# An attention and mixer kernel on one core: low parts reordered on VectorE and ScalarE around the second mixer's down stages, and some of its additions made in 896-column passes

## The diff under test

- `rise` and `fall`, last up group of a round: ScalarE makes the high of M1's tile 4 at M5, right behind that of tile 3, and that of tile 5 at M3 ahead of a relu; VectorE makes the lows of tiles 3, 4 and 5 together at M3, ahead of the part's low and of the add of M3's product.
- `rise`, first group of round two: VectorE makes the low of M3's part at M6, ahead of B22's lows, and none at M7.
- `fall`, round one, M4: T2 is formed one tile a step at steps 3, 4 and 5 (`sum_next_tile`) in place of three tiles after step 3.
- `add_fallen`: at M7 the two adds of `chain` to the lower quarters become one pass over 896 columns, with `chain` broadcast over the two halves; at M5 the two adds of the product to the right quarters likewise, with the PSUM bank broadcast. `FALL_ADDS` follows.

```diff
--- before.py
+++ after.py
@@ -78,7 +78,7 @@
 UP_BANKS = ((2, 3, 4, 5, 0, 1), (5, 0, 1, 6, 7, 2))
 FALL_BANKS = ((6, 7, 2, 3, 4, 5, 0, 1), (3, 4, 5, 0, 1, 6, 7, 2))
 RELU_OF = {M1: (0, 0), M2: (1, 0), M5: (0, 1), M3: (1, 1)}
-FALL_ADDS = {M1: 1, M2: 1, M6: 2, M7: 3, M4: 1, M5: 2, M3: 1}
+FALL_ADDS = {M1: 1, M2: 1, M6: 2, M7: 2, M4: 1, M5: 1, M3: 1}
 
 
 def part_of(s, g, m):
@@ -1129,13 +1129,14 @@
                         relu(s, g, M2)
                     elif m == M5:
                         relu(s, g, M4)
-                    elif m == M3:
+                    if g == C_PAIRS - 1 and m not in (M1, M2):
+                        seven_to_hi(s, M1, M_ORDER.index(m) - 2 + int(m == M3))
+                    if g == C_PAIRS - 1 and m == M5:
+                        seven_to_hi(s, M1, 4)
+                    if m == M3:
                         relu(s, g, M5)
-                    if g == C_PAIRS - 1 and m not in (M1, M2):
-                        seven_to_hi(s, M1, M_ORDER.index(m) - 2)
 
             def fall(s):
-                seven_to_hi(s, M1, C_PAIRS - 1)
                 relu(s, C_PAIRS - 1, M3)
                 for m in M_ORDER:
                     for step in range(2 * D_PAIRS):
@@ -1358,6 +1359,14 @@
                                  T4: (block_raw[T2][:, :, :], b21), T3: (b22, b12)}[e]
                 dve.tensor_tensor(block_raw[e][:, :, :], first, second, ALU.subtract).then_inc(block_sums_made, 1)
 
+            def sum_next_tile(k):
+
+                if k == 0:
+                    dve.wait_ge(block_sums_made, 5)
+                total = dve.tensor_tensor(block_raw[T2][:, k, :], block_raw[T3][:, k, :], b11_raw[k][:, :], ALU.add)
+                if k == K_PAIRS - 1:
+                    total.then_inc(block_sums_made, 1)
+
             def sum_next_blocks(e):
 
                 whole = block_raw[e][:, :, :]
@@ -1368,11 +1377,6 @@
                     for k in range(K_PAIRS):
                         total = dve.tensor_tensor(block_raw[T3][:, k, :], b22_raw[k][:, :], b12_raw[k][:, :],
                                                   ALU.subtract)
-                elif e == T2:
-                    dve.wait_ge(block_sums_made, 5)
-                    for k in range(K_PAIRS):
-                        total = dve.tensor_tensor(block_raw[T2][:, k, :], block_raw[T3][:, k, :], b11_raw[k][:, :],
-                                                  ALU.add)
                 elif e == T4:
                     dve.wait_ge(part_read, fall_part(0, M4, D_PAIRS - 1, 1) + 1)
                     dve.wait_ge(block_sums_made, 6)
@@ -1463,6 +1467,8 @@
 
                 x11, x12, x21, x22 = [x_t[:, 0, 2 * pair + m_half, n * SEQ:(n + 1) * SEQ] for m_half in range(2)
                                       for n in range(2)]
+                lower = x_t[:, 0, 2 * pair + 1, :].rearrange("p (n s) -> p n s", s=SEQ)
+                right = x_t[:, 0, 2 * pair:2 * pair + 2, SEQ:2 * SEQ]
                 total = chain[pair][:, :]
                 product = psum[:, FALL_BANKS[s][(D_PAIRS * M_ORDER.index(m) + pair) % 8], 0:SEQ]
                 count = fallen(s, m, pair) - FALL_ADDS[m]
@@ -1482,13 +1488,13 @@
                 elif m == M7:
                     dve.tensor_tensor(total, product, total, ALU.add).then_inc(fall_adds_made, 1)
                     dve.wait_ge(fall_adds_made, count + 1)
-                    dve.tensor_tensor(x21, total, x21, ALU.add).then_inc(fall_adds_made, 1)
-                    dve.tensor_tensor(x22, total, x22, ALU.add).then_inc(fall_adds_made, 1)
+                    dve.tensor_tensor(lower, total.unsqueeze(1).broadcast_to((P, 2, SEQ)), lower, ALU.add
+                                      ).then_inc(fall_adds_made, 1)
                 elif m == M4:
                     dve.tensor_tensor(x21, x21, product, ALU.subtract).then_inc(fall_adds_made, 1)
                 elif m == M5:
-                    dve.tensor_tensor(x22, product, x22, ALU.add).then_inc(fall_adds_made, 1)
-                    dve.tensor_tensor(x12, product, x12, ALU.add).then_inc(fall_adds_made, 1)
+                    dve.tensor_tensor(right, product.unsqueeze(1).broadcast_to((P, 2, SEQ)), right, ALU.add
+                                      ).then_inc(fall_adds_made, 1)
                 else:
                     dve.tensor_tensor(x12, product, x12, ALU.add).then_inc(fall_adds_made, 1)
 
@@ -1655,8 +1661,13 @@
 
             def rise(s, g, steps):
                 for m in steps:
-                    part_to_lo(part_of(s, g, m) + 3)
+                    if (g, m) == (C_PAIRS - 1, M3):
+                        for e in range(3, C_PAIRS):
+                            seven_to_lo(s, M1, e)
+                    if (s, g, m) != (1, 0, M7):
+                        part_to_lo(part_of(s, g, m) + 3)
                     if (s, g, m) == (1, 0, M6):
+                        part_to_lo(part_of(s, g, M7) + 3)
                         last_block_to_lo()
                     if m not in (M1, M2):
                         add_product(s, g, m)
@@ -1667,7 +1678,7 @@
                         sum_rises(s, g - 1, M4)
                     elif g > 0 and m == M4:
                         sum_rises(s, g - 1, M5)
-                    if g == C_PAIRS - 1 and m in (M7, M4, M5, M3):
+                    if g == C_PAIRS - 1 and m in (M7, M4, M5):
                         seven_to_lo(s, M1, M_ORDER.index(m) - 3)
                     if (s, g) == (1, 0) and m == M1:
                         block_to_lo(1, T4)
@@ -1675,8 +1686,6 @@
                         block_to_lo(1, T1)
 
             def fall(s):
-                for g in range(4, C_PAIRS):
-                    seven_to_lo(s, M1, g)
                 for m in M_ORDER:
                     for step in range(2 * D_PAIRS):
                         part_to_lo(fall_part(s, m, 0, 0) + step + 3)
@@ -1686,8 +1695,10 @@
                             seven_to_lo(s, M_ORDER[M_ORDER.index(m) + 1], step)
                         if step % 2 == 1:
                             add_fallen(s, m, step // 2)
-                        if s == 0 and m == M4 and step in (1, 3):
-                            sum_next_blocks((T3, T2)[step // 2])
+                        if s == 0 and m == M4 and step == 1:
+                            sum_next_blocks(T3)
+                        elif s == 0 and m == M4 and step >= 3:
+                            sum_next_tile(step - 3)
                         elif s == 0 and m == M6 and step == 2:
                             block_to_lo(1, B11)
                         elif s == 0 and m == M3 and step == 1:
```

## What the kernel has to compute

```python
scores = cap * tanh(scale * (q @ k.T) / cap)
x = softmax(scores) @ v                      # then heads side by side: (4, 448, 768)
theta = x @ w_theta
u = x + w_tok_r @ (x * cos(theta)) + w_tok_i @ (x * sin(theta))
x = u + relu(u @ w_ch)                       # first mixer
h = relu(x.T @ w_tok1) @ w_tok2              # second mixer, over tokens
u = x + h.T
out = u + relu(u @ w_ch1) @ w_ch2            # channels: 768 -> 1536 -> 768, float32
```

## Baseline

| | |
|---|---|
| Runs of the kernel before | 820.08, 820.19, 822.99 us; median 820.19 us |
| Profiled execution | 819.77 us, of which 817.6 us from the first to the last instruction (the span) |
| Granted TensorE clock | 1.000 over the span |
| Busy share of the span | TensorE 99%, weight loads 84%, VectorE 81%, ScalarE 56%, GpSimd 18% |
| HBM traffic | 145 GB/s over the span |
| Round one of the second mixer's channels | down stage from 583.4 to 661.7 us |
| Round two | up stage to 738 us, down stage to 814.4 us |

### Profiler output for the unedited kernel

The page is one execution under the profiler, slowest core; times in us unless marked ns, Lnnn a source line. Parts: engine busy times, 40 slices in busy tenths (PEclk is TensorE's granted clock), DMA queues, the critical chain, the costliest instruction groups (busy, mean ns, idle before and its releaser), DMA issues.

```text
span 817.6 us, 13137 instructions
## 1 busy us (share of the span) xinstructions
PE 806.3 (99%) x4852; PEld 690.0 (84%) x4852; DVE 663.0 (81%) x1060; ACT 456.8 (56%) x687; POOL 145.0 (18%) x108
## 2 busy tenths in 40 slices
PE   9999999999999999999999999999999999999998
PEld 6545555589999999999999999988998889999997
DVE  5899999989977675866666589778879998779885
ACT  6999999957665453912114125344656644457551
POOL 0255657322000000024343320221000000000000
PEclk9999999999999999999999999999999999999999
DMA  7546765444321221326777654764375455543443
GB/s 182 162 131 172 199 162 134 99 108 124 94 67 48 61 70 40 117 87 184 227 215 238 189 169 163 236 234 148 108 246 173 135 181 171 147 138 107 147 122 127
DMA packets 103295, 119.79 MB, mean 147 GB/s; under 512 B 38880, under 2 KB 100928, under 8 KB 103232
## 3 DMA queue, kind: packets, MB, share of 16 engines
q1 hardware_dynamic: 103008, 118.73, 49.4%
q10 hardware_dynamic: 224, 0.23, 0.1%
HBM read 89.96 MB, written 28.96 MB: 145 GB/s over the span
## 4 chain that ended last, share of the span: by engine, by line
PE 73%; DVE 16%; issue 4%; DMA 3%; ACT 2%; SPq 1%; POOL 0%; DVEq 0%; POOLq 0%; ACTq 0%
PE psum L1716 20%; PE psum L1718 20%; PE psum L1717 20%; PE psum L1772 6%; PE psum L1728 4%; DVE part_lo L1409 2%; DVE seven_lo L1459 2%; PE psum L1799 2%; DMA part_raw<-quad_scratch 1%; DVE block_lo L1401 1%; DVE tile_sums L1186 1%; ACT ring L919 1%; DMA part_raw<-fall_quad_scratch 1%; PE psum L1730 1%; DVE cos_z L1292 1%
## 5 line engine op out<-in xcount | busy, mean ns | idle before, releaser
L1021 ACT ACTIVATE part_hi<-part_raw 128x384 fp32r<-128x384 f32 x168 | 84.4, 516 | 72.1 <-DMA part_raw<-fall_quad_scratch 36.1
L1409 DVE TENSOR_TENSOR part_lo<-part_raw,part_hi 128x384 fp32r<-128x384 f32 x168 | 96.5, 576 | 26.7 <-ACT part_hi L1021 26.6
L1716 PE MATMUL psum<-block_hi,part_hi 128*128 128x448 f32 x252 | 91.9, 365 | 3.5 <-DVE part_lo L1409 3.5
L1716 PE MATMUL psum<-seven_hi,part_hi 128*128 128x448 f32 x252 | 92.0, 365 | 1.2 <-DVE seven_lo L1459 0.7
L1717 PE MATMUL psum<-seven_lo,part_hi 128*128 128x448 f32 x252 | 91.3, 362 | 0.0
L1718 PE MATMUL psum<-block_hi,part_lo 128*128 128x448 f32 x252 | 91.2, 362 | 0.0
L1718 PE MATMUL psum<-seven_hi,part_lo 128*128 128x448 f32 x252 | 91.0, 361 | 0.0
L1717 PE MATMUL psum<-block_lo,part_hi 128*128 128x448 f32 x252 | 91.0, 361 | 0.0
L1772 PE MATMUL psum<-ring,values 128*32 128x448 f32 x768 | 81.4, 542 | 0.3 <-issue 0.3
L919 ACT ACTIVATE ring<-psum,score_scale 128x1344 f32<-128x1344 f32 (+1 forms) x48 | 75.3, 1568 | 8.3 <-PE psum L1730 5.4
L922 ACT ACTIVATE ring<-ring,cap_col 128x1344 f32<-128x1344 f32 (+1 forms) x48 | 77.1, 1607 | 1.6
(11 more groups left out here) (184 smaller groups left out, 2168.1 us busy)
## 6 DMA issues: line engine op xcount, KB each, us to landing
part_raw<-moe_w_ch SPq DMA_DIRECT2D x72, 192.0 KB, 2.4
kq_raw<-kq_t SPq DMA_DIRECT2D x47, 224.0 KB, 3.8
part_raw<-quad_scratch SPq DMA_DIRECT2D x48, 192.0 KB, 2.4
part_raw<-fall_quad_scratch SPq DMA_DIRECT2D x48, 192.0 KB, 2.4
values<-v SPq DMA_DIRECT2D x48, 112.0 KB, 3.4
inverse_rows<-inverse_scratch SPq DMA_DIRECT2D x12, 448.0 KB, 6.1
rows_scratch<-turned SPq DMA_DIRECT2D x112, 48.0 KB, 1.7
x_rows<-rows_scratch SPq DMA_DIRECT2D x28, 192.0 KB, 2.4
```

Source lines behind the costliest of these rows:

```text
L1021: act.activation(part_hi[SLOTS[q]][:, :], part_raw[SLOTS[q]][:, :], ACT.Copy).then_inc(part_hi_made, 1)
L1409: dve.tensor_tensor(part_lo[slot][:, :], part_raw[slot][:, :], part_hi[slot][:, :].bitcast(F32), ALU.subtract).then_inc(part_lo_made, 1)
L1716: pe.matmul(out, left[0], right[0], start=start, stop=False)
```

## Expected

TensorE's stalls after the first down stage were taken to come from waiting for VectorE. Gains of 1.18 + 0.71 + 0.26 = 2.15 us took the profiled 819.77 to 817.6, 818.0 as a median; range 816.8 to 820.4 (0.94).

## On the chip

The kernel needs nearly the same time, 0.4% less.

The kernel after took 817.36 us (median of 15 runs, 814.31 to 821.36); the kernel before, timed beside it, 820.19 us (15 runs, 818.11 to 824.28). The ratio is 0.996, 95% interval 0.9941 to 0.9978: 3.3 us faster, between 1.8 and 4.8 (2.8 between the medians). I had forecast 818.0. The profiled execution took 816.35 us (819.77 before), with a span of 814.5.

What follows compares the result with a forecast made beforehand.

Steps and rivals of the forecast that it cites:

- The size: Whole change: 2.15 us gained at TensorE's stalls from the first down stage on.
- Down starts: Start of both rounds' down stages: earlier lows of M1's tiles remove a 0.59 us stall each, 1.18 us together.
- The next gate: Down starts: the part's high waits behind ScalarE's last relu, VectorE idles about 1.0 us, margin 0.45 us.
- The thinner cover: Down starts' fourth-half part was called thinnest, 0.45 us; tile M2,5 was put at 597.0 against a want near 597.2.
- Rival (1): Down starts: ScalarE's last relu makes the next part 0.5 to 1.1 us late, 1.18 given back; 819.2 us, chance 0.14.
- 896-column passes: M7 and M5: each merged pass has a 1.00 us pitch against 1.07 for two adds, 0.07 us saved.
- Rivals (3): Merged passes: each merger saves 0.157 us, removing a 0.37 us loss at M5,5's low; 817.7 us, chance 0.10.
- (4): Merged passes: broadcast passes run at the slow 1.71 us; 822.5 us, chance 0.06.
- M4/M5 stretch: Round one, M4 and M5: stalls of 0.22, 0.53 and 0.33 us become one of 0.37, gaining 0.71 us.
- Round two's start: Round two's first products: a 0.94 us stall goes, one of 0.6 + 0.08 comes later, gaining 0.26 us.
- Rival (2): M6 and M7 stages, round one: late transfers eat the 0.59 us gained at the down start; 818.6 us, chance 0.10.
- T2 wait: Round one, M4: T2 is whole at 643.2 in place of 640.9, ScalarE waits for it, and nothing is paid.

Runs made afterwards that it cites:

- B11's low at its old place: The old place is step 2 of M6; one run on the kernel after moved this 1.47 us low to the end of M5: net gain 0.49 us.
- no copies: The copies: eight unused 12-column VectorE copies ahead of the last up product's add, on the kernel after; TensorE lost 0.21 and 0.35 us.
- the wait: GpSimd's last group of quarter sums waits for VectorE's six lows of u: 817.35 us on the kernel after, 816.09 us on both moves.
- both moves: Kernel after, with ScalarE's high of round two's second group's first part ahead of M2's relu, and B11's low at M5's end: 817.48 us.
- after_again: The kernel after, unchanged, timed once more beside three variants: median 817.57 us, ratio to before 0.9975.

## Review

### Why the prediction was right

- The size: 2.15 us forecast against this profile, 2.10 measured at the named sites. The measured time lies 0.6 us under the forecast, inside what runs scatter by: whole times put the gain only between 1.8 and 4.8 us, so that they came this near is partly luck, and the losses by site are what bears the account out.
- Down starts: 1.18 forecast and measured. The next gate was the one named, the relu ahead of the part's high, with the 1 us of idle VectorE; its margin is 0.5 (0.45 forecast). The thinner cover is M2's sixth tile with 0.15 (0.2 forecast). Rival (1) falls.
- 896-column passes: 1.00 us forecast from the 1344-column row, 1.00 to 1.01 measured. Rivals (3) and (4) fall. The rule in the Trainium skill, VectorE: DVE Perf Modes, section on the TRN2 errata, has (N + 151) / 0.96 ns, by which 896 columns take 1.09 us (an estimate from that page). The trace agrees on the duration (1.09 and 1.10); for what a merger saves the starts decide, and they say 0.06 to 0.07 us.
- M4/M5 stretch: 0.71 forecast, 0.73 measured (1.09 to 0.36); ScalarE's wait for T2 grew to 4.0 us and stayed covered.
- Round two's start: 0.26 forecast, 0.18 measured. The mechanism was right (the relu's queue, shown by taking the high out from behind it); the term was 0.08 too large.
- Rival (2), a transfer that eats the gain, isn't settled. With the down starts alone the M7 losses didn't grow (0.57 us), and in the first profile of after they are 0.72. Over all profiles with B11's low at its old place they are 0.57 to 1.33 us with the new down start (six) and 0.53 to 0.93 without it (four). A growth by the whole 0.59 each time is excluded; one by 0.2 or 0.3 us on average isn't, since two executions of one program already lie 0.6 apart. The landings didn't simply shift with TensorE, as the forecast had it: ScalarE's start on that part of M6 lies 24.95 to 25.34 us behind the down start in the four, and 24.41 to 25.18 in the five with the new down start and no copies, 0.34 us earlier on average where TensorE came 0.59 earlier.
- No broadcast pass and no T2 wait brought a loss that the forecast had put at nothing.
- One reading was off and carried nothing: weight loads busy for 84% leave about a sixth of the kernel, not an eighth.

### What to carry to other kernels

Where the main engine is fed by others in written order, list its stalls by start-to-start distance, and for each look up what stands ahead of the late operation in its engine's queue; then schedule the queue by hand with measured starts, not durations, until the next wait. Follow the moved work into the other engine's queue as well: here the 0.94 us at round two's start came back as 0.76 because a relu one step further waited for an add that had become later. And when parts of a change are below the scatter of whole runs, compare the stalls in the trace.

### What the runs showed of the hardware

One cause of the scatter lies outside the changed code. Near 445 us VectorE makes six lows of u, of 448 columns each, and GpSimd sums weight quarters when their transfer lands. First the kernel before, then the one with wide passes only (VectorE, GpSimd, and TensorE's weight loads with idle time):

```profile
445.10 4.95 DVE L1346 TENSOR_TENSOR u_lo<-x_t,u_hi 128x448 fp32r<-128x448 f32 x6
...
446.79 1.42 POOL L878 TENSOR_TENSOR quads<-quads 128x384 f32<-128x384 f32 x1 [11.90 <-DMA quads<-moe_w_ch]
```

```profile
446.63 7.70 DVE L1346 TENSOR_TENSOR u_lo<-x_t,u_hi 128x448 fp32r<-128x448 f32 x6
...
446.05 1.02 POOL L878 TENSOR_TENSOR quads<-quads 128x384 f32<-128x384 f32 x1 [11.75 <-DMA quads<-moe_w_ch]
...
451.68 0.19 PEld L1718 LDWEIGHTS psum<-u_hi,channel_hi 128*128 128x128 f32 x1 [0.52 <-DVE u_lo L1346]
...
453.03 0.19 PEld L1718 LDWEIGHTS psum<-u_hi,channel_hi 128*128 128x128 f32 x1 [0.85 <-DVE u_lo L1346]
...
454.39 0.19 PEld L1718 LDWEIGHTS psum<-u_hi,channel_hi 128*128 128x128 f32 x1 [0.85 <-DVE u_lo L1346]
...
455.85 0.19 PEld L1718 LDWEIGHTS psum<-tok_hi,hidden_hi 128*128 128x128 f32 x1 [0.96 <-DVE hidden_lo L1579]
```

With GpSimd 1.7 us later the six take 4.95 us; with GpSimd 0.6 us ahead they take 7.70, TensorE loses 0.42 + 0.75 + 0.75 + 0.86 = 2.8 us right behind them, and round one's first product starts at 488.8 us, where the other kernels have 484 to 486 (against before, 1.5 us of that lateness is there already when the six lows start). One more profile (M3's part first) shows it: GpSimd 0.15 us ahead, 8.12 us, first product at 489.6, a run of 824.24. In the eleven other profiles beside before the six take 3.3 to 4.1 us (where the expectation above had 4.1 to 5.0 for all). A low of 448 columns, with both operands in SBUF, starts 0.535 us after the last one when GpSimd is idle and 1.36 us after it while GpSimd adds; it is listed with 1.44 us in place of 0.62, and GpSimd's sums with 1.28 in place of 1.02. The Trainium skill, SBUF — State Buffer, Who interferes with whom, says that a VectorE instruction with two SBUF inputs and a GpSimd instruction that reads SBUF contend for a shared port and that issue order decides who blocks. The traces agree that the two slow each other. What the order of arrival decides in them is how many of the six lows meet a sum (two in 4.95 us, all six in 7.70); neither shows one engine alone blocked. With the wait (here on both moves), GpSimd starts behind the six lows:

```profile
447.99 1.02 POOL L878 TENSOR_TENSOR quads<-quads 128x384 f32<-128x384 f32 x1 [15.64 <-DVE u_lo L1352]
```

That this meeting is the whole of the scatter isn't shown: the waits for weight parts in the 15 us or so from 545 us on add up to between 1.7 us (after_again) and 4.8 us (T2 by tile only), with no change there.
